# Order of small steps between two expert layers: gate copies, first used expert, target rows, low part of the tokens, transposes of h

**Trace summary.** How to read it: one execution, slowest core, us unless ns; L and a number is a source line. 1 busy time by engine, 2 the same in 40 slices (tenths; PEclk the granted TensorE clock), 3 DMA queues, 4 the chain that set the end, 5 groups by cost and what they waited for, 6 DMA issues and landing times.

```text
span 1323.3 us, 23458 instructions
## 1 busy us (share of the span) xinstructions
PE 1302.9 (98%) x6897; PEld 1076.1 (81%) x6898; DVE 626.6 (47%) x1358; ACT 526.1 (40%) x830; POOL 201.9 (15%) x319
## 2 busy tenths in 40 slices
PE   8999999999999999999999999999999999999997
PEld 7888788787887888887878888888888888888886
DVE  5466455554554654545543467832221273323621
ACT  4565534435435445345344353332222363213521
POOL 1110000000000000000000002423323353332532
PEclk9999999999999999999999999899999999999999
DMA  4631100100100100100000000562111183213311
GB/s 115 182 114 49 35 1 34 34 0 34 34 0 34 34 0 34 34 12 20 18 32 0 1 32 17 190 233 79 42 37 48 48 298 113 83 40 98 111 34 42
DMA packets 72515, 79.16 MB, mean 60 GB/s; under 512 B 45056, under 2 KB 46112, under 8 KB 72480
## 3 DMA queue, kind: packets, MB, share of 16 engines
q1 hardware_dynamic: 55264, 40.90, 10.5%
q0 software_dynamic: 9984, 28.34, 6.6%
q10 hardware_dynamic: 7232, 9.47, 2.1%
HBM read 60.33 MB, written 19.42 MB: 60 GB/s over the span
## 4 chain that ended last, share of the span: by engine, by line
PE 95%; DVE 2%; issue 1%; DMA 1%; ACT 1%; ACTq 0%; POOL 0%; DVEq 0%; SPq 0%; POOLq 0%
PE PS L656 28%; PE PS L640 28%; PE PS L774 15%; PE PS L804 15%; PE PS L785 2%; PE PS L752 1%; PE PS L546 1%; PE PS L588 1%; PE PS L556 1%; PE PS L575 1%; PE PS L564 1%; DMA x_tok<-in_x_dram 0%; PE PS L742 0%; PE PS L860 0%; DMA x_g<-moe_rows,gather_idx 0%
## 5 line engine op out<-in xcount | busy, mean ns | idle before, releaser
L1236 DVE TENSOR_TENSOR g_lo<-relu_g,g_hi 128x512 fp32r<-128x512 f32 (+1 forms) x144 | 95.4, 663 | 332.2 <-ACT g_hi L965 332.0
L952 ACT ACTIVATE relu_g<-PS 128x512 f32<-128x512 f32 (+1 forms) x144 | 82.7, 574 | 397.5 <-PE PS L640 384.7
L640 PE MATMUL PS<-xt_hi,win_hi 128*128 128x512 f32 (+1 forms) x576 | 217.8, 378 | 1.6 <-DVE xt_lo L1191 1.6
L640 PE MATMUL PS<-xt_hi,win_lo 128*128 128x512 f32 (+1 forms) x576 | 217.4, 377 | 0.0
L640 PE MATMUL PS<-xt_lo,win_hi 128*128 128x512 f32 (+1 forms) x576 | 217.4, 377 | 0.0
L656 PE MATMUL PS<-wout_hi,g_hi 128*128 128x512 f32 x542 | 216.2, 399 | 0.6 <-DVE g_lo L1236 0.6
L656 PE MATMUL PS<-wout_lo,g_hi 128*128 128x512 f32 x542 | 211.4, 390 | 0.0
L656 PE MATMUL PS<-wout_hi,g_lo 128*128 128x512 f32 x542 | 211.2, 390 | 0.0
L1244 DVE CUSTOM_DVE_ANT_0 junk<-y_sb,emb 128x512 bf16<-128x512 f32 x256 | 176.3, 689 | 8.2 <-DVE logit_blk L1244 2.9
L656 PEld LDWEIGHTS PS<-wout_hi,g_hi 128*128 128x128 f32 x542 | 101.8, 188 | 33.3 <-issue 12.1
L640 PEld LDWEIGHTS PS<-xt_hi,win_hi 128*128 128x128 f32 x576 | 108.3, 188 | 23.5 <-issue 2.4
(11 more groups left out here) (250 smaller groups left out, 1700.5 us busy)
## 6 DMA issues: line engine op xcount, KB each, us to landing
we_raw<-in_moe_w_dram SPq DMA_DIRECT2D x28, 1024.0 KB, 5.6
moe_rows<-y_sb ACTq DMA_DIRECT2D x32, 256.0 KB, 2.2
x_tok<-in_x_dram SPq DMA_DIRECT2D x30, 256.0 KB, 4.5
y_sb<-in_moe_w_in_dram POOLq DMA_DIRECT2D x8, 512.0 KB, 3.9
y_sb<-in_moe_w_out_dram POOLq DMA_DIRECT2D x8, 512.0 KB, 4.0
emb<-in_moe_expert_emb_dram SPq DMA_DIRECT2D x4, 512.0 KB, 4.9
x_g<-moe_rows,gather_idx POOLq DMA_INDIRECT x42, 3.4
gate_g<-gates,gather_idx POOLq DMA_INDIRECT x40, 2.3
```

Source lines behind the costliest of these rows:

```text
L640: last = nc.tensor.matmul(PS[:, f % 2, 0:n], w[:, c, f * P:(f + 1) * P], v[:, c, 0:n], start=(m == 0), stop=(m == 3 * CD - 1))
L952: nc.scalar.activation(relu_t[:, 0:n], PS[:, f % 2, 0:n], ACT.Relu).then_inc(relu_done, 1)
L1236: nc.vector.tensor_tensor(g_lo[:, f % 2, 0:n], g_full[:, 0:n], g_hi[:, f % 2, 0:n].bitcast(F32), ALU.subtract).then_inc(glo_done, 1)
```

**Starting point.**

| | us |
|---|---|
| median of 3 runs | 1326.07 (1324.98 to 1326.34) |
| profiled execution, its own time | 1325.95 |
| its span in the profile | 1323.3 |
| TensorE busy in the span | 1302.9 (98%) |
| VectorE busy | 626.6 (47%) |
| ScalarE busy | 526.1 (40%) |
| TensorE's share of the chain that ended last | 95% |

**Reference program.**

```python
x = attention(x, state)                      # rows of 512, after transpose: 4608 x 512
x = (np.maximum(x @ w_in, 0) ** 2) @ w_out   # 512 -> 2048 -> 512
xn = x / (norm(x) + 1e-06); en = emb / (norm(emb) + 1e-06)
logits = xn @ en.T / tau                     # 8 experts
expert_idx = np.argmax(logits, axis=1)
probs = softmax(logits); gate_w = probs[np.arange(N), expert_idx]
for e in range(8):
    mask = expert_idx == e
    h = np.maximum(x[mask] @ w1[e], 0.0)     # 512 -> 1024
    out[mask] = gate_w[mask, None] * (h @ w2[e])
```

**Patch.**

- The copies of the logits and of the best logit move behind the counts of the last rows. TensorE waits for the counts themselves, no longer for a small reduce behind them; the filler there is 20 instead of 22.
- The three steps that find the first used expert move from before the places to before the third of four pieces of `sel_a`.
- GpSimd's gathers wait for the source rows alone (`src_ready`), no longer for the target rows too.
- The first tile's hidden matmuls are ordered so that the low part of the tokens is needed last.
- The table is multiplied out before the transposes of h (in another bank), and copied before the low part of the second tile's tokens.

```diff
-                seq.add(nc.vector.tensor_copy(logits[...], logit_blk[:, 0:tiles * NE]))
                 seq.link(nc.vector.tensor_reduce(pk, lg, AX, ALU.max))
-                seq.add(nc.vector.tensor_copy(best[:, bass.ds(b * TT, tiles)], pk))
...
                 for t in range(tiles):
                     seq.link(nc.vector.tensor_tensor(run_blk[:, t + 1, :], run_blk[:, t, :], hot_blk[:, t, :],
                                                      ALU.add))
                 if tiles < TT:
-                    nc.vector.tensor_reduce(junk_1[:, :], run_blk[:, tiles, :], AX, ALU.add).then_inc(shift_ready, 1)
+                    assert B * LOGIT_BLK + 1 + seq.n == LOGIT_COUNTED
+                seq.add(nc.vector.tensor_copy(logits[...], logit_blk[:, 0:tiles * NE]))
+                seq.add(nc.vector.tensor_copy(best[:, bass.ds(b * TT, tiles)], pk))
...
-            pe.wait_ge(shift_ready, 1)
+            pe.wait_ge(logit_seq, LOGIT_COUNTED)
...
-            keep_warm(22, 3)
+            keep_warm(20, 3)
...
-            r.link(V.tensor_scalar(used_e[:, :], ntl[:, :], 0.0, None, ALU.is_gt))
-            r.link(V.tensor_tensor(least_e[:, :], used_e[:, :], iota_e[:, :], ALU.mult))
-            r.link(V.tensor_reduce(least[:, :], least_e[:, :], AX, ALU.min))
-            V.tensor_scalar(first_i[:, :], least[:, :], float(NE), None, ALU.add).then_inc(first_known, 1)
+            r.add(V.tensor_scalar(used_e[:, :], ntl[:, :], 0.0, None, ALU.is_gt))
...
             for i in range(0, NT, SELA):
                 n = min(SELA, NT - i)
+                if i == 2 * SELA:
+                    r.link(V.tensor_tensor(least_e[:, :], used_e[:, :], iota_e[:, :], ALU.mult))
+                    r.link(V.tensor_reduce(least[:, :], least_e[:, :], AX, ALU.min))
+                    V.tensor_scalar(first_i[:, :], least[:, :], float(NE), None, ALU.add).then_inc(first_known, 1)
...
-            r.add(V.tensor_copy(src_i[:, :], slot_f[:, 1, :]))
+            V.tensor_copy(src_i[:, :], slot_f[:, 1, :]).then_inc(src_ready, 1)
...
-            pool.wait_ge(routed, 1)
+            pool.wait_ge(src_ready, 1)
...
+            pool.wait_ge(routed, 1)
             expert_tile(0, 0)
...
+            def first_hidden():
+
+                pe.wait_ge(xg_hi_done, 1)
+                for n in range(2):
+                    pe.wait_ge(we_lo_done, n + 1)
+                    m = 0
+                    for v, w in ((xg_hi, we_hi), (xg_hi, we_lo), (xg_lo, we_hi)):
+                        if v is xg_lo and n == 0:
+                            pe.wait_ge(xg_lo_done, 1)
+                        for c in range(CD):
+                            last = nc.tensor.matmul(PS[:, n, :], v[:, 0, c, :], weights(w, 0, (n * CD + c) * 512),
+                                                    start=(m == 0), stop=(m == 3 * CD - 1))
+                            m += 1
...
-            expert_hidden(0, 0, 0)
+            first_hidden()
             transpose_x(1, 1)
-            transpose_h(0)
             pe.wait_ge(cols_ready, 1)
...
             last.then_inc(table_mm, 1)
+            transpose_h(0)
...
-            act.wait_ge(shift_ready, 2)
+            act.wait_ge(shift_ready, 1)
...
-            copy_x(1, 1)
             dve.wait_ge(table_mm, 1)
-            V.tensor_copy(table_i[0:1, :, :]..., PS[0:1, 7, 0:(NQ + 2) * TAB]
+            V.tensor_copy(table_i[0:1, :, :]..., PS[0:1, 5, 0:(NQ + 2) * TAB]
                           ).then_inc(tabled, 1)
+            copy_x(1, 1)
```

More of the change, by code:

```diff
@@ L53 @@
 LOGIT_ALL = 1 + B * LOGIT_BLK + 1 + 10 + 2
+LOGIT_COUNTED = 1 + B * LOGIT_BLK + 1 + 5 + 2
 EMB_ALL = 2 * NE + 3
@@ L146, in bass_attention_two_moe @@
         inv2 = sb("inv2", [P, 2])
-        junk_1 = sb("junk_1", [P, 1])
+        pick_e = sb("pick_e", [P, TT])
         stage = y_sb[:, :, :].rearrange("p t d -> p (t d)")
@@ L247, in bass_attention_two_moe @@
         shift_ready, selb_ready = sem("shift_ready"), sem("selb_ready")
+        src_ready = sem("src_ready")
         first_mm, first_known, cols_ready, table_mm = sem("first_mm"), sem("first_known"), sem("cols_ready"), sem("table_mm")
@@ L758, in expert_hidden @@
             def expert_hidden(t, i, k):
-                earliest = isinstance(t, int) and t == 0
-                if not earliest:
-                    pe.wait_ge(we_lo_done, k * NQ + 2)
+                pe.wait_ge(we_lo_done, k * NQ + 2)
                 pe.wait_ge(xg_lo_done, t + 1)
-                if not earliest:
-                    pe.wait_ge(h_relu, t)
+                pe.wait_ge(h_relu, t)
                 slot = k % 2
                 for n in range(2):
-                    if earliest:
-                        pe.wait_ge(we_lo_done, n + 1)
                     m = 0
@@ L774, in expert_hidden @@
                             last = nc.tensor.matmul(PS[:, n, :], v[:, i, c, :], weights(w, slot, at),
+                                                    start=(m == 0), stop=(m == 3 * CD - 1))
+                            m += 1
+                last.then_inc(h_mm, 1)
+            def first_hidden():
[8 more added lines that the diff above has]
+                            last = nc.tensor.matmul(PS[:, n, :], v[:, 0, c, :], weights(w, 0, (n * CD + c) * 512),
                                                     start=(m == 0), stop=(m == 3 * CD - 1))
@@ L825, in _ @@
             keep_warm(4)
-            expert_hidden(0, 0, 0)
+            first_hidden()
             transpose_x(1, 1)
-            transpose_h(0)
             pe.wait_ge(cols_ready, 1)
             for n in range(NQ + 2):
-                last = nc.tensor.matmul(PS[0:1, 7, n * TAB:(n + 1) * TAB], cols[:, n:n + 1], ident[:, 0:TAB],
+                last = nc.tensor.matmul(PS[0:1, 5, n * TAB:(n + 1) * TAB], cols[:, n:n + 1], ident[:, 0:TAB],
                                         start=True, stop=True)
             last.then_inc(table_mm, 1)
+            transpose_h(0)
             transpose_x(2, 0)
@@ L1250, in pick_experts @@
                 lg = logit_blk[:, 0:tiles * NE].rearrange("p (t e) -> p t e", e=NE)
-                hot, tmp, pk = hot_blk[:, 0:tiles, :], tmp_blk[:, 0:tiles, :], pick_blk[:, 0:tiles]
+                hot, tmp, pk, pe_ = hot_blk[:, 0:tiles, :], tmp_blk[:, 0:tiles, :], pick_blk[:, 0:tiles], pick_e[:, 0:tiles]
                 flat = [P, tiles, NE]
@@ L1257, in pick_experts @@
                 ie = iota_e[:, :].rearrange("p (t e) -> p t e", t=1).broadcast_to(flat)
-                seq.add(nc.vector.tensor_copy(logits[:, bass.ds(b * TT * NE, tiles * NE)],
-                                              logit_blk[:, 0:tiles * NE]))
                 seq.link(nc.vector.tensor_reduce(pk, lg, AX, ALU.max))
-                seq.add(nc.vector.tensor_copy(best[:, bass.ds(b * TT, tiles)], pk))
                 seq.link(nc.vector.tensor_tensor(tmp, lg, by_e(pk), ALU.is_equal))
                 seq.link(nc.vector.tensor_tensor(tmp, tmp, ie, ALU.mult))
-                seq.link(nc.vector.tensor_reduce(pk, tmp, AX, ALU.min))
-                seq.link(nc.vector.tensor_tensor(hot, ie, by_e(pk), ALU.is_equal))
+                seq.link(nc.vector.tensor_reduce(pe_, tmp, AX, ALU.min))
+                seq.link(nc.vector.tensor_tensor(hot, ie, by_e(pe_), ALU.is_equal))
                 for t in range(tiles):
@@ L1269, in pick_experts @@
                 if tiles < TT:
-                    nc.vector.tensor_reduce(junk_1[:, :], run_blk[:, tiles, :], AX, ALU.add).then_inc(shift_ready, 1)
+                    assert B * LOGIT_BLK + 1 + seq.n == LOGIT_COUNTED
+                seq.add(nc.vector.tensor_copy(logits[:, bass.ds(b * TT * NE, tiles * NE)],
+                                              logit_blk[:, 0:tiles * NE]))
+                seq.add(nc.vector.tensor_copy(best[:, bass.ds(b * TT, tiles)], pk))
                 seq.add(nc.vector.tensor_copy(onehot[:, bass.ds(b * TT * NE, tiles * NE)],
@@ L1572, in _ @@
             V.tensor_scalar(cols[:, 1:NQ + 1], due_q[:, :], more[:, 0:1], None, ALU.mult).then_inc(cols_ready, 1)
+            dve.wait_ge(table_mm, 1)
+            V.tensor_copy(table_i[0:1, :, :].rearrange("p n t -> p (n t)"), PS[0:1, 5, 0:(NQ + 2) * TAB]
+                          ).then_inc(tabled, 1)
             copy_x(1, 1)
-            dve.wait_ge(table_mm, 1)
-            V.tensor_copy(table_i[0:1, :, :].rearrange("p n t -> p (n t)"), PS[0:1, 7, 0:(NQ + 2) * TAB]
-                          ).then_inc(tabled, 1)
             split_expert(2, 0)
```

**Effect.** The edit hardly moved the run time (+0.15%).

With the change the kernel takes 1327.84 us, the median of 22 runs (1326.52 to 1330.62), against 1326.13 us before (22 runs, 1324.98 to 1327.53). The ratio is 1.0015, with a 95% interval of 1.0009 to 1.0020: it is slower by about 1.7 us, by less than 0.2% at the likeliest. The profiled execution has a span of 1325.5 us, against 1323.3 us.

The account below looks back on a forecast made before the run. The prediction took the first hidden matmul's start in the routing stretch as the bound: about 2.3 us later, with the table's few tenths back and a possibly lower clock, summed to +2.5 us on 1326.07, giving 1328.6 us, range 1325.8 to 1331.2.

Parts of the forecast that it names:

- the early parts of the chain would shorten by 0.9 us: Before the gathers: taking the first used expert out saves about 0.6 us, and counts are handed over some 0.3 us sooner.
- If nothing else moved: Routing stretch: with only the chain to the gathers shortened, the first hidden matmul would come about 2 us earlier.
- the first used expert would be known 5.8 us later: Behind the second piece of sel_a: first used expert found at about 832.2 instead of 826.45 us, delaying its weights' load.
- the exponential would be held up by the split ahead of it: ScalarE: second quarter's split ends about 843.2 against 2.3 us of slack; exponential moves to 843.7, 4.0 us later.
- the gates would hold up quarter 0's low part on VectorE: VectorE: low part ends at about 847.4, so the first hidden matmul starts about 2.3 us later than before.
- everything behind moves with the first hidden matmul: TensorE in the routing stretch: the first hidden matmul's start, 845.11 us before, counts, and all behind it shifts with it.
- The gathers now run into the load, say 0.5 us more: First expert's late load: gathers overlap it, adding 0.5 us and moving the exponential to 843.7 us.
- a lower clock might cost as much or more: TensorE: longer waits may lower its granted clock, costing as much as the few tenths the earlier table gives back, or more.
- the early table gives back a few tenths: Table multiplied out before the transposes of h: returns a few tenths of a microsecond.
- The strongest way to the other side: Quarters land sooner behind their issue, the exponential keeps its time, the gathers' 2 us gain stands: 1324.1 us; faster by over 0.2%: 0.06.
- The sum, +2.5 us: Whole kernel: the predicted net slowdown on 1326.07 us, giving 1328.6 us.
- the half microsecond put on the load: First expert's load: 0.5 us added for the gathers running into it, moving the exponential from about 843.2 to 843.7 us.

**Why the prediction was right, and which step was off.**

The main cause of the measured outcome: moving the search for the first used expert delayed the load of the first expert's weights by 5.9 us (issued at 833.34 instead of 827.48 us), and the way from that load to the first hidden matmul had only 4.1 us of slack. With the search put back to its old place and all else of the change kept, the kernel took 1323.77 us, 2.6 us less than before the change (ratio 0.9981, 0.9972 to 0.9990). With the search alone moved in the kernel before, it took 1329.90 us, 3.5 us more (1.0032, 1.0019 to 1.0044). The whole change took 1327.84 against 1326.13 us (1.0015, 1.0009 to 1.0020). The two parts add up to 0.9 us, where the whole measured 1.7 us; the difference lies within the intervals, and the parts need not add up exactly, since each changes what the other waits for. These two runs show that the late search costs the time. By which way it does, over the exponential and the low part of quarter 0, is read from the traces.

Point by point:

- That the early parts of the chain would shorten by 0.9 us was right: the first piece of `sel_a` began at 829.38 instead of 830.19 us, with everything before the routing 0.15 us later in this execution.
- "If nothing else moved", the first hidden matmul was to come about 2 us earlier. With the search put back the gather was issued 1.0 us earlier (838.41 instead of 839.40 us), and the matmul came 1.25 us earlier (843.86 instead of 845.11): the transposes of the tokens stood behind TensorE's own filler, which the prediction had not counted as a limit. The kernel gained 2.6 us even so.
- That the first used expert would be known 5.8 us later was right: it was ready at 832.32 instead of 826.45 us. The price of taking 0.6 us off one chain was 5.9 us on another, because the three steps went behind two of the four pieces of `sel_a`, which take 1.2 us each, and behind all the work on the places.
- That the exponential would be held up by the split ahead of it in ScalarE's program was right: quarter 1's split began 7.96 us behind the load's issue both times (827.48 to 835.44, and 833.34 to 841.30), and the exponential came directly after it, at 843.12 instead of 839.68 us. ScalarE had nothing to do between 840.57 and 841.30 us, and the input of the exponential was ready at 838.82: it waited for its turn, not for data. The Trainium skill, "PSUM — Partial Sum Buffer", section "Engine vs sequencer instructions", says that the queues of ScalarE, VectorE and GpSimd are strict first in, first out; the trace agrees, with those 4.3 us between the ready input and the start.
- That the gates would hold up quarter 0's low part on VectorE, and by it the first hidden matmul, was right: VectorE idled 4.74 us, wrote the low part from 844.54 to 846.77, and the matmul started at 846.91, 1.8 us later than before. The prediction had said 2.3 us. Of the 5.9 us, 2.3 were taken up where the exponential had waited for its input before, and 1.8 where quarter 0's low part, done at 843.34 before, had lain ready until the tokens' low part was done and the matmul began at 845.11.
- That everything behind moves with the first hidden matmul was not how the chain went. With the change it went from quarter 0's low part on through VectorE, to the table and the second tile, and TensorE waited 0.81 us for the table's columns. Both ways begin at the same low part, so the size came out near.
- "The gathers now run into the load, say 0.5 us more" is the term of the sum that was mis-sized. It was put on the quarters that the exponential waits for, and these lost nothing (the second 7.96 us both times); only the last two quarters, which nothing on the chain waited for, landed later, the last 13.0 us behind its issue instead of 11.6. The gather paid more: issued at 837.70 us, 1.7 us sooner than before, its rows could be transposed only at 844.13, 1.1 us later than before; 6.4 us instead of 3.6. With the change it cost nothing on its own: behind its transposes and the filler TensorE still idled 1.06 us, for quarter 0's low part. But it is a second limit right under the first: with the exponential put ahead of the second split the gather ended last, the first hidden matmul came no sooner (847.05 us), and the kernel took 1327.40 us (ratio 1.0005, 0.9996 to 1.0014), which its time alone does not tell apart from the change. The Trainium skill, "DMA: Bandwidth & Descriptors", section "Queues, rings and completion order", says that a DMA engine takes turns between the queues that have work for it, packet by packet. By that rule a small transfer beside a large one waits for the other's packets at each turn; the trace agrees, with 2.8 us more for the gather and 1.4 us more for the last quarter.
- That a lower clock might cost as much or more did not come true for the change itself: from 843 to 852 us the granted clock was 1.00. It fell with the search moved alone (0.55 from 846 to 849 us) and with the exponential put ahead (0.69), each after a wait for the gather of over 2 us.
- That the early table gives back a few tenths fits: the first hidden matmul was 1.80 us late, the second tile's first matmul 1.55 us (857.00 instead of 855.45). With the search put back it was 0.55 us that were gained between the two. The table's order was not run alone.
- The strongest way to the other side, a load that lands sooner behind its issue, did not happen: 5.3 us to the first split and 7.96 us to the second, before and after. The 1324.1 us that it named were reached the other way, by an early load: 1323.77 us.

The sum, +2.5 us, was 0.8 us over the measured +1.7 us. At the second tile's first matmul the profiled executions differ by 1.55 us: of the 0.95 us missing to the sum, about 0.5 is the half microsecond put on the load, and the rest is the table's gain together with the clock, which cost nothing. To the end the shift then grows to 2.2 us, and no single wait does that. Two tiles took 24.50 us with the change (906.23 to 930.73 us) and 24.46 us before (904.82 to 929.28), and from 905 to 1298 us the shift grows evenly, from 1.41 to 2.14 us. Why the pace differs stays open. It does not go with the change: with the search put back two tiles took 24.50 us too, with the exponential put ahead 24.47 us. So a part of the near hit, 1.7 us measured for 2.5 us forecast, is luck: without that growth the forecast would have been further off. The runs themselves scatter by 4 us.

**What to carry to other kernels.**

A step that costs 0.6 us on the chain may be the one that releases a long transfer: before it is put later, follow what it releases through the whole way back to the chain, here 1 us to the issue, 8 us of load, a split of 1.9 us, and the instruction behind that split in the same engine's program. The slack of that way lay in two places, 2.3 us before the exponential and 1.8 us between quarter 0's low part and the matmul that reads it, and the move used 5.9 us. And a large load moved later meets other transfers there: a small gather on the chain pays for it, and the quarters of the load that follow it do too.

**What the runs showed that was not expected.**

- The first gather of 128 rows took 3.5 to 3.6 us where the load of 4 MB was about to end (the kernel before, and with the search put back), and 6.4 to 6.6 us in the midst of it (three kernels). Its GpSimd instruction was no longer, 1.10 us with the change against 1.22 before. A full DMA is not the only thing that slows a gather: the second one of the kernel before took 5.5 us with the load over, and there the GpSimd instruction itself took 2.97 us.
- The load pays as well, but late. Its second quarter took the same 7.96 us to its split, its last quarter 13.0 us to landing instead of 11.6. The four quarters before, and with the change:

```profile
DMA to landing us min/median/max: 5.2/8.5/11.6
```

```profile
DMA to landing us min/median/max: 5.2/9.1/13.0
```

- With the search put back, TensorE's own filler became a limit: 16 filler matmuls took 6.14 us and the transposes of the gathered tokens followed them without idle time. In their first stretch, 837 to 840 us, the granted clock was 0.50, the lower level (1.2 GHz), though TensorE was busy for all 3 us of it. The clock had fallen (0.79 from 834 to 835 us, then 0.50) while TensorE did the selection products, 128x50 each, and it was back at 1.00 from 842 us, behind the filler. The kernel before had the same 0.50 in that stretch, but there the gather, and not the filler, ended last:

```profile
837.00:840.00 3.00, 3.00 (x16) 3.00 (x16) 2.29 (x11) 0.70 (x2) 1.85 (x5) 0.50 1.00 366
```
